# Three places where the order of ready work changes: the decay logarithm, the gate norms, the gather of an expert tile

**Trace summary.** How to read it: one execution, slowest core, us unless ns; L and a number is a source line. 1 busy time by engine, 2 the same in 40 slices (tenths; PEclk the granted TensorE clock), 3 DMA queues, 4 the chain that set the end, 5 groups by cost and what they waited for, 6 DMA issues and landing times. The chain is left out here.

```text
span 931.0 us, 17686 instructions
## 1 busy us (share of the span) xinstructions
PE 876.3 (94%) x5202; PEld 776.3 (83%) x5203; DVE 432.8 (46%) x923; ACT 361.2 (39%) x701; POOL 267.5 (29%) x266
## 2 busy tenths in 40 slices
PE   3999999999955999999999999969999999999997
PEld 2888888888844788888888888769999999999996
DVE  5676766666779382573889100025231221312120
ACT  4555666666672343343344444223221212211111
POOL 3322222222353554554666433321000010000000
PEclk9999999999986999999999999979999999999999
DMA  5644454546545463543666311034101010000001
GB/s 139 182 109 121 120 144 125 144 120 178 171 148 185 145 196 108 191 153 118 215 221 205 108 38 45 27 109 155 38 22 36 24 35 35 1 35 1 35 1 34
DMA packets 51135, 98.08 MB, mean 105 GB/s; under 512 B 24024, under 2 KB 24024, under 8 KB 51104
## 3 DMA queue, kind: packets, MB, share of 16 engines
q1 hardware_dynamic: 44064, 79.83, 29.5%
q0 software_dynamic: 3440, 11.27, 3.9%
q10 hardware_dynamic: 3600, 6.56, 1.9%
HBM read 79.67 MB, written 17.97 MB: 105 GB/s over the span
## 5 line engine op out<-in xcount | busy, mean ns | idle before, releaser
L745 PE MATMUL psO<-v_sb,pT 128*128 128x73 f32 (+2 forms) x960 | 124.2, 262 | 0.7
L745 PEld LDWEIGHTS psO<-v_sb,pT 128*128 128x128 f32 (+2 forms) x960 | 106.2, 173 | 17.4 <-issue 10.7
L1187 POOL TENSOR_TENSOR m_h_low<-hT,m_h_high 128x512 fp32r<-128x512 f32 x50 | 79.5, 1610 | 103.8 <-ACT hT L1237 103.8
L1288 PE MATMUL m_psH<-wexp,m_x_high 128*128 x400 | 104.8, 405 | 2.3 <-ACT m_x_high L1225 2.3
L839 DVE TENSOR_TENSOR wexp<-raw,wexp 128x1024 fp32r<-128x1024 f32 x60 | 97.8, 1634 | 1.9
L1288 PE MATMUL m_psY<-wexp,m_h_high 128*128 x400 | 97.6, 396 | 1.2 <-ACT m_h_high L1236 1.2
L1539 PE MATMUL o_psU<-x_high,wb_high 128*128 128x384 f32 x288 | 97.5, 338 | 0.0
L1541 PE MATMUL o_psU<-x_high,wb_low 128*128 128x384 f32 x288 | 96.3, 334 | 0.0
L1540 PE MATMUL o_psU<-x_low,wb_high 128*128 128x384 f32 x288 | 96.2, 334 | 0.0
L616 ACT ACTIVATE prob<-negs,rowmin 128x128 f32<-128x128 f32 (+4 forms) x160 | 92.0, 596 | 8.9 <-DVE rowmin L497 8.1
L1288 PEld LDWEIGHTS m_psH<-wexp,m_x_high 128*128 128x128 f32 x400 | 75.5, 194 | 17.9 <-issue 2.9
(11 more groups left out here) (178 smaller groups left out, 1581.5 us busy)
## 6 DMA issues: line engine op xcount, KB each, us to landing
raw<-in_w SPq DMA_DIRECT2D x64, 512.0 KB, 5.0
qk_raw<-in_qk SPq DMA_DIRECT2D x64, 288.0 KB, 4.2
ys_dram<-y ACTq DMA_DIRECT2D x25, 256.0 KB, 2.0
vT_sb<-in_vT SPq DMA_DIRECT2D x16, 288.0 KB, 3.0
raw<-in_wf SPq DMA_DIRECT2D x6, 768.0 KB, 4.5
v_sb<-in_v SPq DMA_DIRECT2D x32, 128.0 KB, 2.5
x_dram<-xall SPq DMA_DIRECT2D x16, 256.0 KB, 3.6
out_rows_dram<-out_rows SPq DMA_DIRECT2D x16, 256.0 KB, 2.0
```

The costliest lines, as they stand in the source:

```text
L745: last = nc.tensor.matmul(psO[0:m, p, u * W:(u + 1) * W], pT[u][0:n, j * m:(j + 1) * m], v_sb[0:n, p, j, :], start=(j == 0), stop=(j == u))
L1187: nc.gpsimd.tensor_tensor(hl[:, half, :], hT[:, half, :], hh[:, half, :].bitcast(F32), ALU.subtract).then_inc(h_lo, 1)
L1288: return nc.tensor.matmul(out, rows[:, c, :], cols, start=start, stop=stop)
```

**Old kernel.**

| | us |
|---|---|
| median of 3 timed runs | 939.91 (939.45 to 946.15) |
| the profiled execution | 933.04 |
| its span | 931.0 |
| TensorE busy | 876.3 (94%) |
| VectorE busy | 432.8 (46%) |
| ScalarE busy | 361.2 (39%) |
| GpSimd busy | 267.5 (29%) |

**Reference program.**

```python
# q, k, v: 4 batches x 8 heads x 576 rows x 64;  f: 4 x 8 x 576
cum = np.cumsum(np.log(np.clip(f, 0.0001, 1.0)), axis=-1)
scores = q @ k.T / sqrt(64) + cum[:, None] - cum[None, :]     # per head, causal mask
x = softmax(scores) @ v                                        # to 2304 tokens x 512
# mixture of 8 experts, 512 -> 1024 -> 512, one expert a token
xn = x / (norm(x) + 1e-6);  en = emb / (norm(emb) + 1e-6)
logits = xn @ en.T / tau
e = argmax(logits);  gate = softmax(logits)[e]
x = gate * (relu(x @ w1[e]) @ w2[e])
# shared last layer, 512 -> 768 -> 512
out = max(x @ w1, x @ w2, x @ w3) @ w_out
```

**Change tried.** There are four edits. At the start VectorE clips f directly behind the first memset instead of behind all nine, and ScalarE computes the logarithm and the sum of squares of the expert embeddings ahead of the first q's high part instead of behind it. In routing VectorE scales the gate's logits by the token norms ahead of the low parts of the first expert's second matrix. The first gather takes its token numbers from `token_at` itself and not from a copy. In the expert stage GpSimd makes a tile's low part ahead of the next gather.

```diff
             nc.vector.memset(zeros[:, :], 0.0).then_inc(zeros_ready, 1)
+            dve.wait_ge(f_loaded, 16)
+            nc.vector.tensor_scalar(logf[:, :], logf[:, :], 0.0001, 1.0, ALU.max, ALU.min).then_inc(clip_done, 1)
             nc.vector.memset(en_pairs[:, :, :], 0.0).then_inc(zeros_ready, 1)
...
             nc.vector.memset(qa[D:D + 2, :, :].bitcast(F32), 1.0).then_inc(zeros_ready, 1)
-            dve.wait_ge(f_loaded, 16)
-            nc.vector.tensor_scalar(logf[:, :], logf[:, :], 0.0001, 1.0, ALU.max, ALU.min).then_inc(clip_done, 1)
             dve.wait_ge(log_done, 1)
...
             act.sem_inc(squared, 1)
-            split_q(0, 0, 1)
             act.wait_ge(clip_done, 1)
             nc.scalar.activation(logf[:, :], logf[:, :], ACT.Ln).then_inc(log_done, 1)
             act.wait_ge(emb_loaded, 32)
             nc.scalar.activation(junk[0:E, :], emb_sb[:, :], ACT.Square, accum_out=en1[:, 0:1]
                                  ).then_inc(square_done, 1)
+            split_q(0, 0, 1)
             act.wait_ge(square_done, 1)
...
-def gather_rows(nc, d):
+def gather_rows(nc, d, tokens):
     nc.gpsimd.indirect_dma_start(d.rows[:, :], None, d.x_dram,
-                                 bass.IndirectOffsetOnAxis(ap=d.token_now[:, :], axis=0)).then_inc(d.rows_loaded, 16)
+                                 bass.IndirectOffsetOnAxis(ap=tokens, axis=0)).then_inc(d.rows_loaded, 16)
...
             pool.wait_ge(d.x_stored, 16 * d.NC)
-            nc.gpsimd.tensor_copy(d.token_now[:, :], d.token_at[:, 0:1]).then_inc(d.now_ready, 1)
-            pool.wait_ge(d.now_ready, 1)
-            gather_rows(nc, d)
+            gather_rows(nc, d, d.token_at[:, 0:1])
...
-            dve.wait_ge(d.pieces_split, d.QW)
-            for q in range(d.QW):
-                dve.wait_ge(d.pieces_high, d.QW + q + 1)
-                piece_low(nc.vector, d, q, *expert_piece(d, 0, 1, q))
-
             dve.wait_ge(norm_done, 1)
             link(nc.vector.tensor_scalar(norm[:, :], norm[:, :], 1e-6, None, ALU.add))
             link(nc.vector.reciprocal(norm[:, :], norm[:, :]))
             nc.vector.tensor_tensor(shift[:, :, :], shift[:, :, :], row(norm[:, :], E), ALU.mult
                                     ).then_inc(shifted, 1)
+            dve.wait_ge(d.pieces_split, d.QW)
+            for q in range(d.QW):
+                dve.wait_ge(d.pieces_high, d.QW + q + 1)
+                piece_low(nc.vector, d, q, *expert_piece(d, 0, 1, q))
...
-                pool.wait_ge(d.now_ready, t + 1)
+                pool.wait_ge(d.now_ready, t)
                 hold(pool, pool_passed)
-                gather_rows(nc, d)
+                gather_rows(nc, d, d.token_now[:, :])
...
+            x_low(0)
             gather(1)
-            x_low(0)
+            x_low(1)
             gather(2)
-            x_low(1)
             h_low(0)
+            x_low(2)
             gather(3)
-            x_low(2)
             h_low(1)
             with pool.Fori(2, NT - 2) as t:
+                x_low(t + 1)
                 gather(t + 2)
-                x_low(t + 1)
                 h_low(t)
```

**Effect.** New time over old: 1.0109, so slower.

| | before | after |
|---|---|---|
| median of 20 timed runs, us | 937.12 (931.33 to 946.15) | 947.33 (941.10 to 958.40) |
| ratio after/before | | 1.0109, 95% interval 1.0088 to 1.0131 |
| the profiled execution, its span, us | 933.04, 931.0 | 944.06, 942.2 |

What follows compares the result with a forecast made beforehand. TensorE, busy for 94% of the span, was taken as the bound, so only its idle stretches could be won: 2.9 + 0.7 + 1.3 + 1.9 = 6.8 us, perhaps 1 more, giving 933.0 us, range 928.5 to 937.5.

Steps and rivals of the forecast that it cites:

- The step that failed: Expert stage: the gather leaves about 1.3 us later, which was taken to fit into its slack.
- The rival that came true: Expert stage: 23 later tiles' rows late by 1.29 us each, costing 30 us, ending near 962; slower by over 1%: 0.03.
- The start: Ahead of the scan: with clip and logarithm first, the scan starts at about 6.2 instead of 9.07, gaining about 2.9 us.
- The first expert tile: First expert tile: the dropped token copy gives about 0.7 us, norms ahead of the low parts about 1.3 us.
- the term: Second expert tile: with the low part ahead of the gather, its 1.88 us wait goes, counted as 1.9 us.

**Why the prediction was wrong.**

It forecast 933.0 us, a gain of 0.7%; the kernel takes 947.33 against 937.12 us, 1.1% more. A loss of over 1% had been given a chance of 0.03.

**The main cause: gathers that leave behind the low part land too late.** With one buffer for gathered rows, a gather can leave only after the turn of the tile before (TensorE's transposing of its rows, which reads the buffer out), and must have landed by the next turn 12.28 us later. The change puts the low part ahead of it, and the low part waits for both of ScalarE's copies. In a tile in which VectorE splits weights the gather was issued 2.71 us after the start of the turn in the kernel before, and 5.55 us after it in the changed one. With only this order put back the changed kernel took 931.89 us, against 936.58 for the kernel before in the same series of runs; with only this order changed in the kernel before it took 951.00 us. With two row buffers and the order of the change it took 930.76 us, so it is the deadline that costs and not the order as such.

**The step that failed** was the sentence that a gather leaving about 1.3 us later fits into its slack. It was wrong three times.

- The delay was taken as one low part. It is 2.84 us in such a tile: about 1.5 for the low part (1.57 us there, 1.28 in tiles without a split), and 1.2 because the token copy used to begin 0.83 us after the start of the turn, while the low part must wait for ScalarE and begins after 2.05; the token copy itself grew by 0.1.
- The slack was never read, and it differs by tile. In the kernel before, from the fifth tile on, a gather landed in 3.3 to 4.0 us in tiles without weight traffic, with 6.5 to 7.2 us to spare; in the six with a full weight split it took 6.2 to 6.6 us and had only 3.2 to 3.4. An average hides this: over all tiles the median landing even fell with the change, from 5.4 to 3.6 us, while those six rose to 7.4 to 8.1.
- The landing itself grew, from 6.4 to 8.1 us in that tile, and the likely reason is that the later gather travels beside more of the next expert's weight loads: while it was under way the DMA engines moved 224 GB/s before and 262 after. With these loads cut to 32 of 1024 columns and the issue as late, it landed in 4.9 us and the kernel took 933.42 us.

3.2 us of slack less 2.84 of delay less 1.7 of longer landing is 1.3 us too late; that turn came 1.37 us late.

The Trainium skill, page "DMA: Bandwidth & Descriptors", section "Queues, rings and completion order", says that each DMA engine takes turns packet by packet between the queues that have work for it. The landing is in line with it, falling from 8.1 to 4.9 us when the other queue had few bytes; the taking of turns itself is seen in no run here.

The Trainium skill, page "SBUF — State Buffer", section "SBUF: two separate sides", says that GpSimd shares a port pair with VectorE, and that a DMA issued from GpSimd can be held up by VectorE's copies because GpSimd writes its descriptors. The trace agrees: the issue took 1.88 us beside the splits and 0.99 without them, and a copy of one word a partition 1.18 and not 0.18 us.

**The rival that came true was priced too high.** The prediction's way to the other side, rows late by a whole low part at each of 23 later tiles, would have cost 30 us. In fact rows were late at 8 tiles, the second, the third and six of those with a weight split. The six later ones cost 10.63 us with what follows from them; about 5 us are the waits themselves, the rest passes while TensorE starts up again. Behind a late turn the first product of the next part starts 1.11 us after the turn's first, and 0.35 us behind one that was on time. What this time consists of was not tried.

**The start was right in kind and mis-sized twice.** Ahead of the scan 2.9 us were expected and 3.54 came, since the log's input had landed early enough for a clip at 2.76 us. (The terms given, a clip from 3.86 us on, its 0.45 and 2.3 of memsets, add up to 6.6 us for the scan and not to the 6.2 written; with the clip at 2.76 they give the 5.5 measured.) The first product came 3.58 us earlier, but only 2.3 us of that were left by the end of attention. Products ran at the slow pace until 24.4 us, against 25.4 before: for 12.7 and not 10.2 us, so the work that came earlier was slow work. Two products of the same size, kernel before:

```profile
23.97 0.41 PE L711 MATMUL psS<-kl,qa 66*128 66x256 f32 x1
...
25.66 0.28 PE L711 MATMUL psS<-kl,qa 66*128 66x256 f32 x1
```

The granted clock reads 1.00 for this whole stretch in both profiles, so the pace is read from the products alone; in the kernel with the order put back such a product took 0.42 us at 232.25 us, where the granted clock was 0.50, the lower level (1.2 GHz). The time of the first product does not settle how long the slow pace lasts: with two row buffers, where the first product starts at 11.72 us, it lasted until about 38 us in the profiled execution.

**The first expert tile was right**: the wait for the high part fell from 2.33 to 0.95 us, 1.38 for the 1.3 forecast. The first gather left 0.29 us behind its token list and not 0.74, so 0.45 for the 0.7 forecast. Little of the 1.38 us shows in the step of that tile, though: with the order put back it took 10.33 us against 10.68 before, since a wait of 0.94 us for the second tile's rows follows. The three terms besides the order (2.9 for the start, 0.7 and 1.3 for the first tile) add up to 4.9 us, and with the order put back the kernel gained 4.7. That agreement is partly luck: 2.3 us of the start's gain are left by the end of attention, and the step from the second turn to the third gained 2.7 us that no term held.

**At the second and third tile the term turned round.** The 1.88 us wait for the low part did go, but waits for rows of 1.47 and 4.24 us came instead. Behind the longer one TensorE's granted clock was at the lower level (0.50 from 309 to 311 us), and 16 products took 5.10 us where on-time tiles take 3.91.

**What to carry to other kernels.**

When an operation moves ahead of a DMA issue on the same engine, read for each tile, not on average, when the transfer is issued, when it lands and when it is needed; the tiles with other traffic beside them decide. What is moved ahead brings its own waits along, so the delay of the issue is more than its busy time. If the order has a use, a second buffer that moves the deadline by a tile makes it harmless: here it turned 947 us into about 931.

**What the runs showed of the hardware that was not expected.**

TensorE's clock fell to the lower level inside attention although the profile shows no gap in TensorE's work. The windows of the kernel with the order put back, and of the kernel after, for the same stretch (us; busy us and instructions by engine; granted clock; DMA share; GB/s):

```profile
228.40:235.60 7.20, 7.20 (x38) 6.77 (x37) 5.00 (x16) 2.35 (x5) 0.47 (x2) 0.53 0.87 276
```

```profile
228.40:235.60 7.20, 7.20 (x60) 6.40 (x60) 5.36 (x19) 4.19 (x9) 1.94 (x3) 1.00 0.92 271
```

TensorE was busy for all of the 7.20 us in both, but did 38 products at a mean clock of 0.53 and 60 at 1.00. The stretch cost 2.9 us: the same products came 0.19 us earlier than in the kernel after ahead of it (227.30 and 227.49 us) and 2.72 us later behind it (245.65 and 242.93). That execution's first turn came at 288.01 us for this reason, so the gain of its start does not show there. The kernels with thin loads and with two row buffers had one and two such stretches in their profiled executions; the two profiled executions of before and after had none. The execution with two row buffers, which also kept the slow pace of the start until about 38 us with TensorE busy throughout from 19 us on, took 939.27 us against a median of 930.76. What sets such stretches off was not tried, and whether they make the spread of the timed runs is open.

The clock also returns later at the output layer: its first products stay at 0.52 us each (granted clock 0.50) until 619.1 us in the kernel before, and until 631.8 us in the kernel after, which begins them only 10.1 us later. Those 2.6 us more at half the pace are about the last 1.2 us of the ledger.
